# First dense layer of seven experts as seven chained products of quarters, in a fused attention and two-MoE kernel

## The edit

The tokens go in nine blocks of 256. Expert 0 computes the first layer as before, in tiles of twice 128 tokens by two chunks of features. For experts 1 to 7 the product of a block (256 x 512) with W1 (512 x 1024) is cut into quarters and made by the seven products of Strassen's scheme in Winograd's form: each is 128 tokens by 256 of the contraction by 512 features, written as 24 matmuls with 128 columns in one PSUM bank. The sums of quarters of x are made once (GpSimd adds, ScalarE and VectorE cut, DMA puts them in DRAM and brings each block back per expert); the sums of quarters of W1 are made per expert by GpSimd, and W1 is cut in seven pieces in place of four. Products 1, 6, 7 and 4 are added one after another in the same PSUM bank. ScalarE copies partial sums to SBUF (`read_part`), VectorE adds a bank to such a copy (`join`), and then ReLU and the cut into high and low follow. The order on TensorE per block is products 1, 5, 2, 6, output tile 0 whole, products 3, 7, 4, output tile 1 whole. The remainder of the diff moves buffers, spreads the work on the weights over nine blocks, and moves the routing work of the last rows.

```diff
-BLK = 384
+BLK = 256
+STEPS = 4
+HDX = 20
+XB_COLS = 7 * 2 * KC // 2 * 128
...
+        QUARTER = ((0, 0), (1, 1), (1, 0), (0, 0), (0, 1), (1, 1), (1, 0))
+        PRODUCTS = {1: ("A11", 0), 5: ("S1", 3), 2: ("A12", 2), 6: ("S2", 5), 3: ("S4", 1), 7: ("S3", 4), 4: ("A22", 6)}
+        X_FROM = {"A11": (0, 512), "A12": (256, 512), "A22": (1024, 256),
+                  "S1": (1536, 256), "S2": (2048, 256), "S3": (2560, 256), "S4": (3072, 256)}
+        ORDER = {0: (1, 5), 1: (2, 6), 2: (3, 7), 3: (4,)}
+        CHAINS = (0, 1, 2), (3, 2, 1)
...
+            def weight_sums(e, k):
+
+                for i, (dst, p, q) in enumerate((((0, 0), (0, 1), (0, 0)), ((0, 1), (1, 1), (0, 1)),
+                                                 ((1, 1), (1, 1), (0, 0)), ((1, 0), (1, 0), (1, 1)))):
+                    if i != 1:
+                        pool.wait_ge(wlo_done, k + (1, None, 2, 3)[i])
+                    if i > 0:
+                        pool.wait_ge(wsum_done, 4 * (e - 1) + i)
+                    pool.tensor_tensor(rawq[:, dst[0], :, 512 * dst[1]:512 * dst[1] + 512],
+                                       rawq[:, p[0], :, 512 * p[1]:512 * p[1] + 512],
+                                       rawq[:, q[0], :, 512 * q[1]:512 * q[1] + 512], ALU.subtract).then_inc(wsum_done, 1)
...
+            def product(e, blk, ub, p, slot, odd):
+
+                n = ub - NB
+                chain, crossed, single = (ps[:, bank, :] for bank in CHAINS[1 - odd])
+                if p == 1:
+                    if blk == 0:
+                        pe.wait_ge(wlo_done, a_pieces(e, 0))
+                    pe.wait_ge(xb_in[blk % 3], 48 * (e - 1) + 16 * (blk // 3) + 16)
+                    pe.wait_ge(hhi_done, STEPS * (NB - 1) + 1 if isinstance(ub, int) and ub == NB else STEPS * (ub - 1))
+                if p == 5:
+                    if isinstance(ub, int) and ub == NB:
+                        pe.wait_ge(hhi_done, STEPS * (NB - 1) + 2)
+                    else:
+                        pe.wait_ge(c_done, 3 * n - 2)
+                if p == 2:
+                    if isinstance(ub, int) and ub == NB:
+                        pe.wait_ge(hhi_done, STEPS * (NB - 1) + 3)
+                    else:
+                        pe.wait_ge(c_done, 3 * n - 1)
+                if p in (6, 3, 7):
+                    pe.wait_ge(part_read, 3 * n + {6: 1, 3: 2, 7: 3}[p])
+                if p == 4:
+                    pe.wait_ge(c_done, 3 * n + 3)
+                o = {1: chain, 6: chain, 7: chain, 4: chain, 5: crossed, 3: crossed, 2: single}[p]
+                name, k = PRODUCTS[p]
+                x0, step = X_FROM[name]
+                for a in range(4):
+                    m = 0
+                    for c in range(2):
+                        for sw, sx in ((0, 0), (0, 1), (1, 0)):
+                            at = x0 + step * sx + 128 * c
+                            last = pe.matmul(o[:, 128 * a:128 * a + 128], wq[slot][:, k, sw, c, 128 * a:128 * a + 128],
+                                             xb[:, blk % 3, at:at + 128], start=(a == 0 and m == 0 and p in (1, 5, 2)), stop=(m == 5),
+                                             skip_group_check=True)
+                            m += 1
+                last.then_inc(prod_done, 1)
+
+            def hidden_step(e, blk, ub, k, slot, odd):
+
+                if not strassen(e):
+                    hidden(blk, k)
+                    return
+                for p in ORDER[k]:
+                    product(e, blk, ub, p, slot, odd)
+
+            def output(e, blk, ub, k, slot, odd, halfway=None):
+
+                tt, half = k // 2, k % 2
+                if blk == 0 and k == 0:
+                    pe.wait_ge(wlo_done, a_pieces(e, 1))
+                if half == 0:
+                    pe.wait_ge(hlo_done, STEPS * ub + (2 if strassen(e) and tt == 0 else STEPS))
+                    if due(BT * ub + tt - 1):
+                        pe.wait_ge(yacc_done, BT * ub + tt - 1)
+                if halfway is not None and half == 1:
+                    halfway()
+                for f in range(4 * half, 4 * half + 4):
                     for sh, sw in ((0, 0), (0, 1), (1, 0)):
-                        last = pe.matmul(ps[:, Y_PS + tt, :], hbuf[:, blk % 2, sh, f, 128 * tt:128 * tt + 128],
-                                         ring[:, slot, 2 + sw, D * f:D * f + D],
-                                         start=(n == 0), stop=(n == 3 * FC - 1))
-                        n += 1
-                last.then_inc(y_done, 1)
-
-
-            def turn_rows(j, read):
+                        last = pe.matmul(ps[:, Y_PS + tt, :], hbuf[:, odd, sh, tt, f, :], w2[slot][:, sw, D * f:D * f + D],
+                                         start=(f == 0 and (sh, sw) == (0, 0)), stop=(f == FC - 1 and (sh, sw) == (1, 0)),
+                                         skip_group_check=True)
+                if half == 1:
+                    last.then_inc(y_done, 1)
...
                 for par in range(2):
                     e = 2 * c + par
                     for blk in range(NB):
                         ub = NB * e + blk
+                        odd = (par + blk) % 2
                         end = last and par == 1 and blk == NB - 1
-                        for j in range(FC):
+                        for k in range(STEPS):
                             if blk < NB - 1:
-                                hidden(e, blk + 1, ub + 1, j, par)
+                                hidden_step(e, blk + 1, ub + 1, k, par, 1 - odd)
                             elif not end:
-                                hidden(e + 1, 0, ub + 1, j, 1 - par)
+                                hidden_step(e + 1, 0, ub + 1, k, 1 - par, 1 - odd)
                             if last and par == 1:
-                                turn_between(blk, j)
-                                logits_between(blk, j)
-                                if j in MEET:
-                                    rows_copied(blk, j)
-                            if end and j == 4:
+                                turn_between(blk, k)
+                                logits_between(blk, k)
+                            if end and k == 1:
                                 pe.wait_ge(consts, 4)
                                 pe.wait_ge(ident_done, 2)
                                 prefix(0, EARLY, 1)
-                            if end and j == 5:
-                                turn_rows(EARLY, EARLY)
-                            if j in MEET:
-                                output(e, blk, ub, MEET[j], par, late_rows if end and j == 6 else None)
-                            if end and j == 6:
-                                row_logits(EARLY + 1)
-
-
-            pe.wait_ge(xsplit_done, H // 2)
-            for j in range(4):
-                hidden(0, 0, 0, j, 0)
-
-            for j in range(4, FC):
-                hidden(0, 0, 0, j, 0)
-                if j == 4:
-                    pe.wait_ge(xsplit_done, PAIRS - 1)
-                    pe.wait_ge(last_split, 1)
-                    pe.wait_ge(gate_cut, 1)
-                for t in range(5 * (j - 4), min(5 * (j - 3), NT)):
-                    n = 0
-                    for sx, sw in ((0, 0), (0, 1), (1, 0)):
-                        for c in range(KC):
-                            last = pe.matmul(LG_PS[:, t, :], xT[:, sx, c, 128 * t:128 * t + 128], gate_w[:, sw, c, :],
-                                             start=(n == 0), stop=(n == 3 * KC - 1))
-                            n += 1
+                            if end and k == 3:
+                                turn_rows(NT - BT)
+                            if k % 2 == 1:
+                                output(e, blk, ub, k - 1, par, odd)
+                                output(e, blk, ub, k, par, odd)
...
+            def read_part(ub, i, p, odd):
+
+                n = ub - NB
+                bank = CHAINS[1 - odd][1 if i == 1 else 0]
+                act.wait_ge(prod_done, 7 * n + p)
+                act.wait_ge(hlo_done, STEPS * (ub - 1) + (1, 3, 2)[i])
+                act.activation(sums[:, i, :], ps[:, bank, :], ACT.Copy, scale=2.0 ** -HDX).then_inc(part_read, 1)
+
+            def relu_sum(ub, i, count, h, c0, odd):
+
+                n = ub - NB
+                act.wait_ge(c_done, 3 * n + count)
+                if count == 1:
+                    act.wait_ge(y_done, BT * (ub - 1))
+                act.activation(h_half(odd, 0, h, c0), sums[:, i, :], ACT.Relu).then_inc(hhi_done, 1)
+
+            def relu_chain(ub, odd):
+
+                n = ub - NB
+                bank = CHAINS[1 - odd][0]
+                act.wait_ge(prod_done, 7 * n + 7)
+                act.wait_ge(hlo_done, STEPS * ub)
+                act.activation(tbuf[:, 0, :], ps[:, bank, :], ACT.Relu, scale=2.0 ** -HDX)
+                act.activation(h_half(odd, 0, 1, 0), ps[:, bank, :], ACT.Relu, scale=2.0 ** -HDX).then_inc(hhi_done, 1)
+
+            def load_x(blk):
```

(105 more changed lines are left out.)

570 lines of the change are left out of this document (357 added, 213 removed).

## The program it belongs to

```python
N, D, E, F = (2304, 512, 8, 1024)

def _moe_ref(x, w_gate, w1, w2):
    logits = x @ w_gate
    logits = logits - logits.max()
    P = np.exp(logits)
    for _ in range(8):
        P /= P.sum(1, keepdims=True) + 1e-09
        P /= P.sum(0, keepdims=True) + 1e-09
        P *= N / E
    out = np.zeros((N, D), dtype=np.float32)
    for e in range(E):
        h = np.maximum(x @ w1[e], 0.0)
        ye = h @ w2[e]
        out += P[:, e:e + 1] * ye
    return out.astype(np.float32)

def reference(**kwargs):
    attn_out = _attn_ref(**attn_kwargs)
    x = np.ascontiguousarray(attn_out.transpose(0, 2, 1, 3)).reshape(B * S, H * D)
    x = _moe_ref(x=x, **moe_kwargs)          # dense, eight experts
    return _moe2_ref(x=x, **moe2_kwargs)     # one expert per token
```

## Where the time went without the edit

| what | value |
|---|---|
| measured times, us | 2063.56, 2067.52, 2069.84 (median 2067.52) |
| the profiled execution, its span | 2062.7 us, 31690 instructions |
| TensorE matmul busy | 2032.3 us (99%), 12658 matmuls |
| TensorE weight load busy | 1206.2 us (58%) |
| VectorE busy | 1008.4 us (49%) |
| ScalarE busy | 696.3 us (34%) |
| GpSimd busy | 174.8 us (8%) |
| chain that ended last | TensorE 96%: L668 36%, L687 36% |
| granted TensorE clock from 700 to 1700 us | 1.00 of full speed |

### Its profile

How to read it: one execution, slowest core, us unless ns; L and a number is a source line. 1 busy time by engine, 2 the same in 40 slices (tenths; PEclk the granted TensorE clock), 3 DMA queues, 4 the chain that set the end, 5 groups by cost and what they waited for, 6 DMA issues and landing times.

```text
span 2062.7 us, 31690 instructions
## 1 busy us (share of the span) xinstructions
PE 2032.3 (99%) x12658; PEld 1206.2 (58%) x12658; DVE 1008.4 (49%) x1606; ACT 696.3 (34%) x1372; POOL 174.8 (8%) x179
## 2 busy tenths in 40 slices
PE   7999999999999999999999999999999999899998
PEld 6888755555555555555555555555555565566775
DVE  6888855544444444444444444444444433644433
ACT  6666533333333333232333333333323332222221
POOL 0753300000000000000000000000000000211110
PEclk9999999999999999999999999999999999899999
DMA  7222111221122112212211221221122240731600
GB/s 215 65 63 65 47 63 61 82 82 41 41 82 82 42 55 99 93 41 82 83 41 42 82 82 42 93 103 51 41 82 82 82 184 21 277 142 45 272 26 8
DMA packets 93247, 169.38 MB, mean 82 GB/s; under 512 B 60454, under 2 KB 60582, under 8 KB 89776
## 3 DMA queue, kind: packets, MB, share of 16 engines
q1 hardware_dynamic: 89104, 157.92, 21.7%
q0 software_dynamic: 4000, 9.45, 1.4%
HBM read 126.19 MB, written 44.83 MB: 83 GB/s over the span
## 4 chain that ended last, share of the span: by engine, by line
PE 96%; DVE 1%; DMA 1%; SPq 1%; issue 0%; ACT 0%; POOL 0%; POOLq 0%; DVEq 0%
PE ps L668 36%; PE ps L687 36%; PE ps L869 6%; PE ps L853 4%; PE ps L612 3%; PE ps L627 3%; PE ps L855 2%; PE ps L591 2%; PE ps L600 1%; DMA arena<-in_k_dram 1%; PE ps L576 1%; PE ps L732 1%; PE ps L824 1%; PE ps L702 0%; SPq L360 0%
## 5 line engine op out<-in xcount | busy, mean ns | idle before, releaser
L668 PE MATMUL ps<-arena 128*128 128x384 f16 x4608 | 774.4, 326 | 0.4 <-issue 0.4
L687 PE MATMUL ps<-arena 128*128 128x512 f16 x3456 | 769.6, 379 | 0.0
L668 PEld LDWEIGHTS ps<-arena 128*128 128x128 f16 x4608 | 450.4, 98 | 312.3 <-issue 0.8
L687 PEld LDWEIGHTS ps<-arena 128*128 128x128 f16 x3456 | 338.1, 98 | 391.1 <-DVE arena L1164 0.2
L973 ACT ACTIVATE arena<-ps 128x384 f32<-128x384 f32 x384 | 188.5, 491 | 1019.5 <-PE ps L668 1015.5
L1268 DVE TENSOR_TENSOR arena<-arena 128x384 f16<-128x384 f32 x384 | 214.0, 557 | 312.8 <-ACT arena L977 311.7
L1323 DVE SCALAR_TENSOR_TENSOR arena<-ps,wt,arena 128x512 f32<-128x512 f32 x126 | 94.5, 750 | 435.2 <-PE ps L687 435.0
L977 ACT ACTIVATE arena<-ps 128x384 f16<-128x384 f32 x384 | 186.0, 484 | 0.0
L1148 DVE TENSOR_REDUCE wg<-arena 128x1 f32<-128x1024 f32 x128 | 154.8, 1211 | 28.6 <-DMA arena<-in_moe_w_dram 28.5
L1164 DVE SCALAR_TENSOR_TENSOR arena<-arena,wsc 128x1024 f16<-128x1024 f32 x124 | 158.3, 1277 | 0.8 <-ACT arena L939 0.6
L939 ACT ACTIVATE arena<-arena,wsc 128x1024 f16<-128x1024 f32 x124 | 142.6, 1150 | 1.9 <-DVE wsc L1095 1.9
(11 more groups left out here) (203 smaller groups left out, 1184.8 us busy)
## 6 DMA issues: line engine op xcount, KB each, us to landing
arena<-in_moe_w_dram SPq DMA_DIRECT2D x32, 2048.0 KB, 8.8
split_weights<-arena SPq DMA_DIRECT2D x16, 2048.0 KB, 7.4
arena<-split_weights SPq DMA_DIRECT2D x8, 4096.0 KB
arena<-in_q_dram SPq DMA_DIRECT2D x16, 288.0 KB, 3.6
arena<-in_k_dram SPq DMA_DIRECT2D x16, 288.0 KB, 3.9
arena<-in_v_dram SPq DMA_DIRECT2D x2, 2304.0 KB, 12.6
x_rows<-arena SPq DMA_DIRECT2D x18, 256.0 KB, 2.4
arena<-in_v_dram SPq DMA_DIRECT2D x32, 128.0 KB, 2.3
```

What stands on the lines that cost most here:

```text
L668: last = pe.matmul(o, ring[:, slot, sw, FF * c + 128 * j:FF * c + 128 * j + 128], xT[:, sx, c, BLK * blk:BLK * blk + BLK], start=(n == 0), ...
L687: last = pe.matmul(ps[:, Y_PS + tt, :], hbuf[:, blk % 2, sh, f, 128 * tt:128 * tt + 128], ring[:, slot, 2 + sw, D * f:D * f + D], start=(n ...
```

## On the chip

Run time went up by 1.8%.

| | time, us | ratio to before, 95% interval |
|---|---|---|
| before | 2065.88 (median of 4 timed beside it) | |
| after | 2102.69 (2101.58 to 2103.67) | 1.0178 [1.0163, 1.0192] |

The change makes the kernel 37 us slower. The profiled execution of after spans 2101.2 us, 38.5 us more than that of before. These are the lines of its page (busy and shares; the costliest groups) that answer to the table before and to the earlier trace rows.

The account below looks back on a forecast made before the run. TensorE was taken to bound the dense mixture. Terms of -85 us (products), +65 us (join waits) and +7 us (changed ends) summed to -13 us, so 2054 us, range 2022 to 2090 us.

Parts of the forecast that it names:

- changed ends: Expert 0 to 1, the last rows' transposes waiting on their accumulation, four late tiles instead of three: 7 us more.
- The wait for the join: Product 4 waits in product 7's PSUM bank for VectorE's join: about 1.0 us per block, 63 times, 65 us more.
- two small terms: Within the join wait: another engine starts 0.03 us behind the drain; TensorE's restart with its weight load takes 0.15 us.
- What the products save: First layer, experts 1 to 7: 1512 matmuls at 0.056 us replace 576 at 0.168; 12.1 us less each, 85 over seven.
- Expert 0: First layer of expert 0: 864 matmuls of 256 columns take about the same 97 us as before.
- The strongest other side that I named: VectorE or ScalarE, in strict order with 1.2 us weight cuts, reach joins late: 32 us more, 2086 us.
- The slower side: Whole kernel slower than before by over 0.3%: chance 0.28.

## Afterwards

### Why the prediction was wrong

The forecast was 2054 us: 85 us less matmul time in seven experts, 65 us more of waiting for the join, 7 us of changed ends. Measured were 2102.69 us, 37 us slower than before. The main cause of the loss against the kernel before is that the 64 us that Strassen's products really save are used up by a hole of 1.04 us per block in front of product 4 (63 blocks, 66 us), so that the 28 us that the sums of x cost in expert 0 come on top with nothing against them. Both were shown by runs: with product 7 issued before product 3, so that product 3 covers the join, the kernel took 2043.05 us, 60 us less; with the arithmetic of the sums of x, their cuts and their stores left out, and the join's hole kept, it took 2074.53 us, 28 us less. Against the forecast, 49 us are missing: 21 us of a saving priced too high, and 29 us of expert 0, which the forecast held unchanged.

**The wait for the join: right.** The forecast said about 1.0 us, 63 times, 65 us, from the drain of the last matmul, VectorE's 0.69 us and a restart. The timeline shows 1.04 us, and the reordering gave 60 us back. Inside it two small terms were off and offset each other: the join began 0.13 us behind the drain and not 0.03, and the restart took 0.06 us and not the estimated 0.15. That the total came out so close is partly luck.

**What the products save: the first step that failed, a term mis-sized by 21 us.** The forecast was 85 us, the measured saving 64. I took a 384-column matmul at 0.168 us, the busy time of its group over its count, and a 128-column one from the distance between two starts, 0.056 us. The second was right (0.0558 us measured). But these are two different measures, and the first is not the time of one matmul in a full pipeline, as I had called it. A group's busy time also holds the end of the last matmul of every burst, 0.16 us in which the next group is already running: the two matmul groups of before add up to 1544 us, while eight experts at 186.9 us each are 1495 us. From start to start the wide matmul takes 0.1625 us, an expert's first layer 93.6 us and not 96.8, and the seven products 84.4 us: 9.2 us per expert, 64 in all, in place of 85. The count falls by an eighth, but narrow matmuls pay 0.0025 us each over their columns three times where a wide one pays once. With the 384-column matmuls of the kernel before split in three, it ran 30 us slower, 23 of which are that payment.

**Expert 0: the second and larger step that failed, a term put at nothing that measured 28.8 us.** The forecast had expert 0 at about the same time as before, because its matmuls take about the same, and 7 us for changed ends. The rest of the ends was about that: 4.8 us at the end of the dense mixture, and 2.1 us ahead of it in this execution (0.1 to 2.9 us in the other runs that keep the change). Expert 0 was not: I had counted its matmuls but not looked at what else was put there. The sums of x go to GpSimd, ScalarE and VectorE in just that expert. TensorE then waited 22 us in three stops for hidden tiles, and some 4 us more went where the granted clock was at its lower level after them. A further stop of 2.95 us without a releaser, at 252 us, stands in every run of the changed kernel, with the sums or without, and not in the kernel before; its cause was not tried.

**What makes those stops.** My first theory, ScalarE held by stores, gave only 2.3 us back with two more buffers. Moving the sums from GpSimd to VectorE gave 16.9 us, although VectorE then has 23 us more to do; so it is not the amount of VectorE's work but what GpSimd's sums do beside it. A low part of a hidden tile took 2.30 us beside GpSimd's sums and 0.68 us without. That this lengthening is the way in which the sums cost time is argued from the trace: no run kept the sums on GpSimd and took the lengthening away. (A rival, ScalarE standing for sums that GpSimd delivers late, is small: its waits for them and their stores were 13.8 us with the sums on GpSimd and no reductions, and 12.2 us with the sums on VectorE.) GpSimd's pauses of 6 us and more between sums and reductions are not enough by themselves: with 24 one-column additions that make it pass as often, the kernel took 2027.48 us against 2026.12. With GpSimd's sums kept and its reductions replaced by copies, 7.0 of the 16.9 us came back, and 10 stayed; the profiled executions put the two parts at about half each. How the 7 divide between a reduction that starts late behind long sums and the pause in front of it stays open. With the sums on VectorE, four store buffers take another 7 us away, where they had given 2.3 and 3.5 us with the sums on GpSimd: a smaller cost that stood behind the larger one.

**The strongest other side that I named** was VectorE and ScalarE reaching joins late in every block, for 2086 us. That did not happen: once the order covered the join, six experts in a row ran at 178 to 180 us each, and the only other hole was one of about 2 us between experts 3 and 4. The slower side came true for another reason, expert 0.

With the terms as measured, -64 + 66 for the seven experts, 29 for expert 0 and 7 for the ends make 38 us, the difference of the two spans.

### What to carry to other kernels

Take the price of one instruction in a full pipeline from start to start in a timeline, for both sides of a comparison; a group's busy time over its count also holds the drain of every burst, and mixing the two made 21 us out of nothing here. Where a chain of products accumulates in one bank that another engine must read in between, put an independent product between the reader and the next writer: this one swap of two products was worth 60 us and turned a loss into a gain. One-time preparation put "beside" a full stage has to be costed on the engines of that stage in order, and elementwise work on GpSimd can count against VectorE; with the order of the products, the place of the sums and the number of store buffers changed the kernel takes 2017 to 2019 us, 2.3% less than before.

### What the runs showed of the hardware that was not expected

- A VectorE operation with two SBUF operands took 2.30 us in place of 0.68 beside GpSimd's elementwise sums; VectorE's reduction of one SBUF operand (1210 and 1212 ns) and its scaling out of PSUM (746 and 748 ns) were unchanged, but a small addition with one SBUF operand went from 176 to 618 ns in the mean.
- GpSimd stood idle at least 5.85 us each time it passed between an elementwise operation and a reduction over the partitions in expert 0 (most often 5.9 us towards a reduction and about 7 us towards a sum), even for additions of one column.
- A 128-column fp16 matmul, each with a weight load of its own, started every 0.0558 us over bursts of 96; the load did not set the pace.
- After an 11 us stop an output tile took 7.74 us in place of 5.34; the granted clock was at its lower level (0.50) from 308.2 to 321 us.
